# Three weight units instead of four split inside attention's loop, with the second unit's load and the fifth pair's queries and keys issued later

### Which function is being tuned?

```python
# attention: batch 2, heads 8, seq 576, head_dim 64
q_d, k_d, v_d = (a.reshape(B, H, S // 4, 4, D).mean(axis=3) for a in (q, k, v))
out_up = np.repeat(sm_attn(q_d, k_d, v_d), 4, axis=2)
mask = np.abs(pos[:, None] - pos[None, :]) < 4
out_local = softmax(where(mask, scale * q @ k.T, -1e9)) @ v
x = (out_up + out_local).transpose(0, 2, 1, 3).reshape(1152, 512)
# first layer: d_model 512, d_ff 2048
h = x @ w_in
x = (h * (1.0 / (1.0 + np.exp(-h)))) @ w_out
# experts: E 4, F 1024
for e in range(E):
    out += p[:, e:e + 1] * (np.maximum(x @ w1[e], 0.0) @ w2[e])
```

### Which lines change?

Before, units 0, 1, 2 and 3 were loaded in steps 0, 1, 4 and 6 of the load queue, and split in ScalarE's steps 1, 2, 4 and 8. Now the loads stand in steps 0, 3, 5 and 7, and units 0, 1 and 2 are split in ScalarE's steps 1, 3 and 8. GpSimd makes their low parts in its steps 2, 3 and 9 (before: 2, 3, 5 and 9, for four units). Unit 3 is split by the code behind the loop, in one instruction of 1024 columns on GpSimd. The load of the queries and keys of pair 4 (`XHALF`), which stands in step 3, waits in addition for the first pair's value products (`pv_done` of 1). `flat` only lets `low_unit` be called with a constant unit.

```diff
--- before.py
+++ after.py
@@ -202,7 +202,9 @@
             if 0 <= n < N:
                 do(n)
 
-        EARLY = {1: 0, 2: 1, 4: 2, N: 3}
+        LOAD_AT = {0: 0, 3: 1, 5: 2, 7: 3}
+        HIGH_AT = {1: 0, 3: 1, N: 2}
+        LOW_IN = {2: 0, 3: 1, N + 1: 2}
         XHALF = N // 2
 
         def x_of(x, n):
@@ -290,6 +292,8 @@
                 if n >= 2:
                     sp.wait_ge(s_full, n - 1)
                     sp.wait_ge(qkd_ready, 2 * n - 2)
+                if n == XHALF:
+                    sp.wait_ge(pv_done, 1)
                 sp.dma_start(qk_raw[:, n % 2, :], qk[n]).then_inc(qk_in[n % 2], 16)
 
             def load_v(n):
@@ -317,10 +321,8 @@
                 stage(s + 1, load_qk)
                 stage(s - 1, load_win)
                 stage(s, load_v)
-                if s in (0, 1):
-                    early_unit(s)
-                if s in (4, 6):
-                    early_unit(s // 2)
+                if s in LOAD_AT:
+                    early_unit(LOAD_AT[s])
                 if s == 3:
                     sp.dma_start(pr[:, :, :].rearrange("p t e -> p (t e)"), probs).then_inc(pr_in, 16)
 
@@ -410,12 +412,13 @@
             def low(dst, raw, hi):
                 return pool.tensor_tensor(dst, raw, hi.bitcast(F32), ALU.subtract)
 
+            def flat(x, u):
+                return x[:, u, :] if isinstance(u, int) else x[:, bass.ds(u, 1), :].rearrange("p o n -> p (o n)")
+
             def low_unit(u, s):
 
-                at = bass.ds(u, 1)
                 pool.wait_ge(whi_done, u + 1)
-                low(w_lo[:, at, :].rearrange("p o n -> p (o n)"), w_raw[:, s, :],
-                    w_hi[:, at, :].rearrange("p o n -> p (o n)")).then_inc(w_ready, 1)
+                low(flat(w_lo, u), w_raw[:, s, :], flat(w_hi, u)).then_inc(w_ready, 1)
 
             def low_quarters(u):
                 pool.wait_ge(whi_done, u + 1)
@@ -431,8 +434,8 @@
                 stage(s - 1, down_v)
                 if s - 4 in range(XHALF - 1):
                     x_low(s - 4)
-                if s - 1 in EARLY:
-                    low_quarters(EARLY[s - 1])
+                if s in LOW_IN:
+                    low_quarters(LOW_IN[s])
 
             down_qk(0)
             for s in range(N + 2):
@@ -443,6 +446,7 @@
                     for s in range(RAW):
                         low_unit(i * RAW + s, s)
 
+            low_unit(FIRST - 1, (FIRST - 1) % RAW)
             pool.wait_ge(pv_done, N)
             pool.wait_ge(xf_done, N + 1)
             low_units(FIRST, HALF)
@@ -607,8 +611,8 @@
                 stage(s - 2, evac_up)
                 if s - 3 in range(XHALF):
                     x_high(s - 3)
-                if s in EARLY:
-                    split_hi(EARLY[s])
+                if s in HIGH_AT:
+                    split_hi(HIGH_AT[s])
 
             def hidden1(t, f):
                 act.wait_ge(h_full, t + 1)
@@ -684,7 +688,7 @@
                 copy(*window_mask(c)).then_inc(mask_set, 1)
             for s in range(N + 2):
                 step(s)
-            AHEAD = len(EARLY)
+            AHEAD = len(HIGH_AT)
             for f in range(FT1):
                 if f >= 2:
                     hidden1(f, f)
```

### Where does the old version spend its time?

How to read it: one execution, slowest core, us unless ns; L and a number is a source line. 1 busy time by engine, 2 the same in 40 slices (tenths; PEclk the granted TensorE clock), 3 DMA queues, 4 the chain that set the end, 5 groups by cost and what they waited for, 6 DMA issues and landing times.

```text
span 654.1 us, 10913 instructions
## 1 busy us (share of the span) xinstructions
PE 642.6 (98%) x4545; PEld 592.9 (91%) x4545; DVE 177.6 (27%) x332; ACT 222.7 (34%) x456; POOL 270.6 (41%) x218
## 2 busy tenths in 40 slices
PE   8899999999999999999999999999999999999997
PEld 6778999999999999988889899899888899889896
DVE  6585311111111111322321422321422321422411
ACT  4576644222224433542123432123432124432110
POOL 4798686000006476661008860018860028860000
PEclk9799999999999999999999999999999999999999
DMA  9694334100000012120002320001310002300111
GB/s 271 173 256 120 129 110 148 32 1 1 0 1 1 1 65 65 34 96 2 1 0 65 119 75 1 1 0 65 128 65 1 0 2 73 120 1 1 48 49 48
DMA packets 11240, 38.76 MB, mean 59 GB/s; under 512 B 1536, under 2 KB 1536, under 8 KB 11200
## 3 DMA queue, kind: packets, MB, share of 16 engines
q1 hardware_dynamic: 11200, 38.19, 18.9%
HBM read 35.83 MB, written 2.36 MB: 58 GB/s over the span
## 4 chain that ended last, share of the span: by engine, by line
PE 86%; POOL 6%; DVE 2%; issue 2%; DMA 2%; ACT 1%; SPq 0%; POOLq 0%; DVEq 0%; ACTq 0%
PE ps L999 52%; PE ps L1012 15%; PE ps L1058 15%; POOL w_lo L411 2%; DMA w_raw<-w 2%; DVE o_acc L863 1%; POOL v L378 1%; ACT w_hi L505 1%; PE ps L950 1%; PE ps L984 1%; POOL x_lo L407 1%; PE ps L909 1%; PE ps L957 1%; PE ps L971 0%; POOL vd L383 0%
## 5 line engine op out<-in xcount | busy, mean ns | idle before, releaser
L411 POOL TENSOR_TENSOR w_lo<-w_raw,w_hi 128x1024 fp32r<-128x1024 f32 (+2 forms) x60 | 116.9, 1958 | 167.9 <-ACT w_hi L505 167.6
L999 PE MATMUL ps<-w_hi,g_lo 128*128 128x512 f32 x288 | 113.7, 395 | 0.0
L999 PE MATMUL ps<-w_lo,g_hi 128*128 128x512 f32 x288 | 113.2, 393 | 0.0
L999 PE MATMUL ps<-w_hi,g_hi 128*128 128x512 f32 x288 | 113.0, 392 | 0.0
L643 ACT ACTIVATE g_hi<-ps 128x384 fp32r<-128x384 f32 x80 | 38.6, 489 | 161.6 <-PE ps L999 131.6
L846 DVE SCALAR_TENSOR_TENSOR g_lo<-ps,g_hi 128x384 fp32r<-128x384 f32 x80 | 43.5, 556 | 129.9 <-ACT g_hi L643 129.9
L816 DVE TENSOR_TENSOR g_lo<-ps,g_hi 128x384 fp32r<-128x384 f32 x48 | 26.8, 557 | 165.8 <-ACT ps L620 165.8
L999 PE MATMUL ps<-x_hi,w_hi 128*128 128x384 f32 x192 | 65.1, 339 | 1.5 <-DVE g_lo L846 1.5
L1012 PE MATMUL ps<-x_hi,w_hi 128*128 128x384 f32 x192 | 65.0, 338 | 0.6 <-POOL x_lo L407 0.6
L999 PEld LDWEIGHTS ps<-w_hi,g_lo 128*128 128x128 f32 x288 | 54.0, 188 | 12.3
L1058 PE MATMUL ps<-g_lo,w_hi 128*128 128x384 f32 x192 | 64.9, 338 | 0.0
(11 more groups left out here) (110 smaller groups left out, 1038.3 us busy)
## 6 DMA issues: line engine op xcount, KB each, us to landing
w_raw<-w SPq DMA_DIRECT2D x48, 512.0 KB, 3.4
qk_raw<-qk SPq DMA_DIRECT2D x8, 579.0 KB, 6.6
v_win<-vw SPq DMA_DIRECT2D x16, 216.0 KB, 3.9
v_raw<-vr SPq DMA_DIRECT2D x8, 288.0 KB
out<-o_acc SPq DMA_DIRECT2D x9, 256.0 KB, 2.0
pr<-probs SPq DMA_DIRECT2D x1, 18.0 KB, 4.2
```

The costliest lines, as they stand in the source:

```text
L411: return pool.tensor_tensor(dst, raw, hi.bitcast(F32), ALU.subtract)
L999: ins = pe.matmul(dst, w, x, start=(start and n == 0), stop=(stop and n == len(pairs) - 1), skip_group_check=True)
```

### How long did it take before?

| | |
|---|---|
| time, median of 3 runs | 657.54 us (654.25 to 658.28) |
| profiled execution, its own time | 655.89 us |
| its span | 654.1 us |
| PE busy | 642.6 us (98%) |
| GpSimd (POOL) busy | 270.6 us (41%) |
| ScalarE (ACT) busy | 222.7 us (34%) |
| VectorE (DVE) busy | 177.6 us (27%) |
| mean TensorE clock granted | 0.994 |
| granted clock, 20 to 22 us | 0.95 |
| granted clock, 22 to 28 us | 0.50 |
| granted clock, 28 to 30 us | 0.84 |
| granted clock, 30 to 130 us | 1.00 |

### What happened to the run time?

The kernel needs nearly the same time, 0.45% more.

The changed kernel is slower: 659.40 us in the median of 18 executions against 655.26 us for 18 of the kernel before beside it, ratio 1.0045 with a 95% interval of 1.0026 to 1.0063. One of the 18 took 1284.21 us at a clock of 1.000 and is left out of the comparison and the interval. Run again later, beside 31 executions of the kernel before (median 654.73 us), it took 657.46 us, ratio 1.0040 (1.0011 to 1.0069).

What follows compares the result with a forecast made beforehand. TensorE was taken as the loop's narrowest engine, GpSimd hardly behind; what counts is the first layer's start. Gains of 4.7 + 0.5 less 1 to 2 gave 3 to 4 us from 657.54: 653.8 us, range 650.3 to 657.8.

Steps and rivals of the forecast that it cites:

- TensorE's gap of 1.83 us in the first value products: Attention's loop, step from 19.01 us: gap probably shrinks or goes, with the slow clock behind it, up to 4.7 us won.
- the base of the sum, 657.54 us: Whole kernel: the time before the change, 657.54 us, from which 3 to 4 us were to be taken.
- instructions that come late, through full queues: First value products: cause read for the 1.83 us gap; the change takes 512 KB out and holds 579 KB.
- the second unit's load, now directly ahead of its split: Attention's loop: the load's new place may hold ScalarE for about 1 us, given back.
- GpSimd follows: Attention's loop: GpSimd would then bind, but loses 2.78 us and 0.55 us, so can follow for about 4 us.
- the 0.5 us for which the first layer waited for the low part of x: First layer's start: a wait of 0.55 us, counted as 0.5 us won in the sum.
- the ninth unit comes late behind the loop: Behind the loop: low part ends near 92.7 us, TensorE wants it at about 91.7, so 1 us more.
- The strongest way to the other side: Loop and behind: gap stays with its slow clock, late unit and second unit's split add 1 us each, 659 us.

Runs made afterwards that it cites:

- the second trace of the changed kernel: No edit against the changed kernel, run again; traced execution of 658.05 us, median 657.46 us, ratio 1.0040 to the kernel before.
- the changed kernel's first trace: The change against the kernel before; trace of its fastest execution, 654.27 us, span 652.5 us, clock 1.000; median 659.40 us.

### Why was the prediction wrong?

The prediction was 653.8 us, some 0.6% faster; the kernel became 0.45% slower (659.40 us, ratio 1.0045, interval 1.0026 to 1.0063).

**The main cause.** The held load of the fifth pair's queries and keys (579 KB) and the second unit's load (512 KB) now go out within 2 us of each other, once the first value products are done. In the second trace of the changed kernel the unit's load was issued at 23.61 us and took 7.2 us to land; ScalarE stood 2.13 us at its split, and the evacuation of the turned probabilities, which follows the split in ScalarE's program, kept TensorE waiting 2.02 us. Behind that wait the granted clock was 0.50 (1.2 GHz of 2.4) from 34 to 42 us. The first layer started at 57.74 us, against 53.98 us in the one execution whose wait was 1.56 us with no fall of the clock behind it. With the second unit's load alone moved one step ahead of where the change puts it, in front of the hold, it landed in 4.7 us, the wait was gone, and the kernel took 654.21 us (ratio 0.9995 to before, 0.9969 to 1.0020) in place of 657.46 to 659.40. Without the hold it landed in 4.4 us and the kernel took 653.30 us (0.9992, 0.9957 to 1.0027). So neither the hold nor the late load costs this by itself; their meeting does. The wait comes with the loss: with it (the changed kernel in both comparisons and the one with four units in the loop) 36 of 37 executions had a mean clock of 0.995 or less; with it taken away, by the load's place (alone or with its split) or by the hold's removal, 7 of 30 did (2, 2 and 3 of 10), and 11 of 30 at 0.997 or less. With the split alone one step later ScalarE's wait was gone too, but GpSimd made the unit's low part ahead of what TensorE wanted, TensorE waited 2.52 us for it in the trace, and the kernel took 658.72 us, 8 of 10 executions at 0.995 or less. In which stretch the clock fell is seen in the traced executions alone.

**Step by step.**

- That TensorE's gap of 1.83 us in the first value products, seen in the trace of the kernel before, would go with the slow clock behind it, for up to 4.7 us: the gap did go from the traces of the changed kernel, and the first step took 5.95 us in place of 10.54. The size was wrong, and this is the first failed step: I took one traced execution as the rule. The kernel before had a mean clock of 0.995 or less in only 12 of 31 executions, and 0.999 or more in 13, with a median span of 651.4 us against the trace's 654.1. An execution without the stretch has nothing of the 4.7 us to win. For the same reason the base of the sum, 657.54 us from three executions, was high; over 31 the median is 654.73.
- That this gap is made of instructions that come late, through full queues. The traces fit the first half. A packet of 16 KB of instructions lands ahead of the end of each such gap, and TensorE goes on 1.3 to 1.6 us after it: it landed at 20.02 us and the gap ended at 21.50 in the trace of before; 23.21 and 24.79 without the hold; 22.68 and 24.18 with the second unit's load one step earlier; 22.71 and 24.25 (a gap of only 0.29 us) with the load and split back in their old places. In the changed kernel's first trace the two such packets landed at 17.43 and 21.87 us, and no gap is there. Which engine a packet is for is not in the record. The second half, the full queues, stays open: the packet was late where the queues were full ahead of it (a DMA share of 0.80 and 0.82 from 17 to 19 us before, 0.11 and 0.53 in the changed kernel's first trace), but no run changed the traffic alone, and from 24 to 30 us the queues were 1.00 to 1.05 busy in that trace with no such gap.
- That the second unit's load, now directly ahead of its split, may hold ScalarE for about 1 us: this is the step that turned the sign. The place was right, the size was not: ScalarE was held 1.68 and 2.13 us and TensorE 1.56 and 2.02 us in the two traces, and the 1 us named nothing of the 579 KB that the hold puts ahead of the unit. And it was priced as a wait alone. The next run of value products began 33.65 - 25.44 = 8.21 us after the one before, 2.3 us over an undisturbed 5.87, the one after it another 9.74 us later, 3.9 us over: 6.2 us, of which the wait is 2.0. The prediction had that very price before it, in the gap of 1.83 us that cost 4.67 us, and did not apply it to the wait it foresaw. The Trainium skill, "TensorE: Matmul & The Clock Gate", Part 1, says that the chip's watch on TensorE runs free of the kernel's start, so that the same kernel differs from one execution to the next. The runs agree as far as they go: of the changed kernel's 27 executions compared one had a mean clock of 1.000 and 26 one of 0.995 or less, and its trace at 1.000 has a wait of 1.56 us with no slow clock behind it, where one of 1.49 us had it with the four units back in the loop.
- That GpSimd follows, since the third unit's 2.78 us leave the loop: right where the clock held: the first layer started at 53.98, and at 52.75 us without the hold, against 56.77 before. Which part of that is the third unit's and which the missing gap's is not separated, but with the third unit back in the loop, the rest of the change kept, the first layer started at 57.52 us, against 57.74 in the changed kernel's second trace: with the slow clock there, the third unit's place brought no gain at the start.
- That the 0.5 us for which the first layer waited for the low part of x would be won too: it was not, where the clock held. TensorE waited 0.56 us for it in the changed kernel's first trace, 0.55 before. In the second trace the wait was gone, since TensorE itself came later.
- That the ninth unit comes late behind the loop, for 1 us more: right in mechanism and size. Its low part was done near 89.8 us in the first trace of the changed kernel, and TensorE waits 0.93 and 1.06 us for it, and 1.02 to 1.09 us in every other kernel with three units in the loop. With four units in the loop again there is no such wait. It costs no clock: TensorE's clock stays at 1.00 there in each trace.
- The strongest way to the other side, at 659 us, came near the measured time partly by luck (its terms, 657.54 + 1 + 1, give 659.5): it had the late ninth unit and the wait for the second unit's split right in kind, but it had the gap near 20 us stay with its slow clock, on a base that was high. That gap went, and a new wait near 31 us, with a slow clock of its own, took its place.

**The sum as it should have been.** At full clock the kernel before has a median span of 651.4 us, the changed kernel 652.5 us in its one such execution: the gap it clears is not there, and its two new waits are. In the others it is 656.3 us in the second trace. Weighed by how often each occurs, the change turns a slow clock that about four in ten executions had (18 of 50 at 0.995 or less) into one that nearly all have (26 of 27).

The rest of the change shows no gain either. At a clock of 0.999 or more the median spans are 651.5 us without the hold, 651.6 with the second unit's load one step earlier and 652.4 with its load and split put back, against 651.4 before. In each trace the span is the first layer's start, plus the wait for the ninth unit, plus 597.4 us, within 0.3 us but for one. So an estimate of the first layer's start in such an execution of the kernel before is 651.4 - 597.4 = 54.0 us; the three traces have it at 52.75, 52.84 and 53.17, about 1 us sooner, and the wait of 1.02 to 1.09 us for the ninth unit takes that back.

### What carries over to other kernels?

A wait of a microsecond or two on TensorE inside a loop of small matmuls is to be priced with the slow clock that may follow: here 2.0 us of wait came to 6.2 us. Ask of a held load what the queue releases behind it, and who waits for the last of these. And look at the clock of several executions before a stretch of one trace is counted as something to win.

### What did the runs show of the hardware?

The traces hold waits of like length with and without a fall of the clock behind them: 1.49 us with, 1.56 us without, in the same place of the loop; and 2.52 us without, with the split one step later, at 42 to 44 us. So the length of one wait does not tell; the share of executions does. A short wait well inside the first layer, between large matmuls, did not bring the slow clock: each wait of 0.93 to 1.09 us near 90 us left the clock at 1.00. The wait of 0.56 us at the very start of that layer did have it behind it in one trace (0.50 from 54 to 56 us), with the second unit's load one step earlier. And the same 512 KB took 4.4 us or 7.2 us to land, issued within 0.13 us of the same point of the span, with and without the 579 KB issued 1.8 us ahead of them.

The gaps of TensorE with no releaser stand in two places of the program in every trace that has one: behind the 31st of 72 value products (1.83 us before, 0.19 us with the four units back in the loop) and behind the 65th of 72 score products (0.89, 0.62, 0.29 and 0.25 us). Each ended 1.3 to 1.6 us after a 16 KB packet of instructions had landed.
